# A gated linear attention with two MLPs: prologue and chunks 1 to 4 in another order, with part of the work on GpSimd

**Trace summary.** One profiled execution on the slowest core, in us unless ns is written; L12 is line 12 of the kernel. 1 busy time (PEld: TensorE's weight loads), 2 busy tenths in 40 slices (PEclk: granted clock), 3 DMA queues, 4 the chain that ended last, 5 costly groups with the idle time before them and its releaser, 6 DMA issues.

```text
span 1148.5 us, 24631 instructions
## 1 busy us (share of the span) xinstructions
PE 1096.1 (95%) x9922; PEld 999.8 (87%) x9922; DVE 675.6 (59%) x1013; ACT 660.4 (58%) x1310; POOL 270.2 (24%) x301
## 2 busy tenths in 40 slices
PE   5767899999999999999999999999999999999998
PEld 3657789999999999999999998888888888888887
DVE  6888989989898988988995013432222222222212
ACT  7779888888888888988884355312222122121211
POOL 1002324434444443444345551000000000000000
PEclk7889999999999999999999999999999999999999
DMA  4322232221221222122211143100000000000000
GB/s 153 122 84 71 71 83 65 75 63 46 63 63 44 63 79 75 44 77 64 64 29 28 36 153 124 55 28 28 29 28 20 9 28 28 1 28 1 28 1 28
DMA packets 42896, 62.54 MB, mean 54 GB/s; under 512 B 3872, under 2 KB 36256, under 8 KB 42400
## 3 DMA queue, kind: packets, MB, share of 16 engines
q1 hardware_dynamic: 42784, 60.97, 16.9%
HBM read 46.77 MB, written 14.16 MB: 53 GB/s over the span
## 4 chain that ended last, share of the span: by engine, by line
PE 72%; DVE 10%; ACT 9%; issue 6%; DMA 1%; SPq 0%; POOL 0%; DVEq 0%; ACTq 0%; POOLq 0%
PE bank L1586 9%; PE bank L1587 9%; PE bank L1585 9%; PE bank L1609 4%; PE bank L1605 4%; PE bank L1607 4%; PE bank L1474 4%; PE bank L1476 4%; PE bank L1475 4%; PE bank L1494 4%; PE bank L1498 4%; PE bank L1496 4%; DVE QN L1144 2%; PE bank L1393 2%; PE bank L1412 2%
## 5 line engine op out<-in xcount | busy, mean ns | idle before, releaser
L1281 DVE TENSOR_TENSOR prod<-bank,silu 128x512 f32<-128x512 f32 x72 | 49.8, 691 | 291.5 <-PE bank L1587 282.3
L923 ACT ACTIVATE silu<-bank 128x512 f32<-128x512 f32 x60 | 35.9, 598 | 269.6 <-PE bank L1587 269.6
L558 POOL CAST ghi<-rg 128x384 fp32r<-128x384 f32 (+1 forms) x144 | 97.4, 677 | 385.1 <-ACT rg L762 384.6
L560 POOL TENSOR_TENSOR glo<-rg,ghi 128x384 fp32r<-128x384 f32 (+1 forms) x144 | 165.3, 1148 | 11.5
L1474 PE MATMUL bank<-xhi,win_hi 128*128 128x384 f32 (+1 forms) x432 | 142.5, 330 | 5.1 <-ACT rg L759 2.9
L1494 PE MATMUL bank<-ghi,wout_hi 128*128 128x384 f32 (+1 forms) x432 | 139.7, 323 | 1.8 <-POOL glo L560 0.8
L1476 PE MATMUL bank<-xhi,win_lo 128*128 128x384 f32 (+1 forms) x432 | 138.7, 321 | 0.0
L1475 PE MATMUL bank<-xlo,win_hi 128*128 128x384 f32 (+1 forms) x432 | 138.4, 320 | 0.0
L1498 PE MATMUL bank<-ghi,wout_lo 128*128 128x384 f32 (+1 forms) x432 | 137.9, 319 | 0.0
L1496 PE MATMUL bank<-glo,wout_hi 128*128 128x384 f32 (+1 forms) x432 | 137.6, 319 | 0.0
L759 ACT ACTIVATE rg<-bank 128x384 f32<-128x384 f32 (+1 forms) x144 | 65.2, 453 | 72.3 <-PE bank L1476 71.7
(11 more groups left out here) (154 smaller groups left out, 2591.8 us busy)
## 6 DMA issues: line engine op xcount, KB each, us to landing
gates_sb<-in_gates SPq DMA_DIRECT2D x48, 192.0 KB, 2.5
qk_sb<-in_qk SPq DMA_DIRECT2D x24, 384.0 KB, 3.5
v_sb<-in_v SPq DMA_DIRECT2D x24, 192.0 KB, 3.5
xT_scratch<-yT SPq DMA_DIRECT2D x48, 96.0 KB, 2.0
x<-y1T_scratch SPq DMA_DIRECT2D x6, 768.0 KB, 4.5
out<-o_sb SPq DMA_DIRECT2D x5, 768.0 KB, 3.5
xin<-xT_scratch SPq DMA_DIRECT2D x6, 576.0 KB, 4.9
y1T_scratch<-y1s SPq DMA_DIRECT2D x6, 576.0 KB, 3.8
```

What stands on the lines that cost most here:

```text
L560: pool.tensor_tensor(glo[:, g, 0:t], rg[:, j % 2, 0:t], ghi[:, g, 0:t].bitcast(F32), ALU.subtract)\
```

**Starting point.**

- median of 3 runs: 1152.7 us (1149.38 to 1153.3)
- profiled execution, and its span: 1150.09 us, 1148.5 us
- busy over the span: PE, DVE, ACT, POOL: 95%, 59%, 58%, 24%
- chain that ended last: PE, DVE, ACT, issue: 72%, 10%, 9%, 6%
- first near queries of chunks 1, 2, 3, 4 on VectorE: 26.77, 48.02, 69.32, 95.98 us
- diagonal copies of chunks 1 and 2 on ScalarE: 1.71 us each

**Reference program.**

```python
mag = np.sqrt(a_re * a_re + a_im * a_im)
scale = np.minimum(mag, 0.999) / (mag + 1e-06)
a_re_n, a_im_n = a_re * scale, a_im * scale            # (B, H, S, D) = (4, 8, 768, 48)
for t in range(S):                                     # S_re, S_im: complex state, D x D per head
    new_re = ar * S_re - ai * S_im                     # ar, ai: the gates of step t
    new_im = ar * S_im + ai * S_re
    S_re, S_im = new_re + k_t v_t, new_im
    y[t] = q_t @ S_re
x = y as (3072, 384)
x = square(relu(x @ w_in)) @ w_out                     # 384 -> 2048 -> 384
out = (silu(x @ w_gate) * (x @ w_val)) @ w_out2        # 384 -> 1536 -> 384
```

**Change tried.** GpSimd subtracts as well as casts the three pieces of w_in, subtracts the first piece of w_out, copies the diagonal scores of chunks 1 and 2, and splits the first x. In the early chunks the signs come before the decays and y is copied out before the logarithms; in the prologue the sines come before the squares of chunk 2. The second piece of w_out is subtracted in chunk 4, one work of chunk 4 is dealt to chunk 3 and the others of chunk 4 to earlier slots, and the `keep_awake` products are put elsewhere, with more of them.

```diff
@@ -355,7 +355,7 @@
         STREAM += of_unit(NU - 1, WORKS[2:])
 
 
-        PACE = {1: (0,) * 11, 2: (0,) * 11, 3: (0, 0, 0, 0, 2, 2, 0, 0, 0, 0, 0), 4: (1,) * 10 + (0,), 5: (1,) * 11}
+        PACE = {1: (0,) * 11, 2: (0,) * 11, 3: (0, 0, 0, 1, 2, 2, 0, 0, 0, 0, 0), 4: (2,1,1,1,1,1,1,1,0,0,0), 5: (1,) * 11}
         SLOT, dealt = {}, 0
         for n in range(1, NC + 1):
             for i, count in enumerate(PACE.get(n, (1,) * 10 + (0 if n % 3 == 2 else 1,))):
@@ -450,7 +450,8 @@
                     sp.wait_ge(s_wlo, max(i - 1, 0))
                     sp.dma_start(staged(stage1, i, dims), src).then_inc(s_wst[i % 2], 16)
                 else:
-                    sp.wait_ge(s_wlo, i)
+                    if i > KT3:
+                        sp.wait_ge(s_wlo, i)
                     sp.dma_start(stage_out[:, :, :], src).then_inc(s_ost, 16)
 
             load_gates(0, 0, 1)
@@ -543,12 +544,45 @@
             pool.memset(half_pi[:, :], math.pi / 2).then_inc(s_init, 1)
             pool.memset(minus_half_pi[:, :], -math.pi / 2).then_inc(s_init, 1)
 
-            for i in range(KT3):
+            def weight1(i):
                 src, hi, lo, dims = PIECES1[i]
-                pool.wait_ge(s_wst[i % 2], 16 * (i // 2 + 1))
-                if i == 1:
+                if i < KT3:
+                    pool.wait_ge(s_wst[i % 2], 16 * (i // 2 + 1))
                     pool.wait_ge(ev["theta"], 1)
-                pool.tensor_copy(hi, staged(stage1, i, dims)).then_inc(s_whi_in, 1)
+                    x = staged(stage1, i, dims)
+                    pool.tensor_copy(hi, x).then_inc(s_whi_in, 1)
+                    pool.wait_ge(s_whi_in, i + 1)
+                else:
+                    pool.wait_ge(s_whi_out, 1)
+                    x = stage_out[:, :, :]
+                pool.tensor_tensor(lo, x, hi.bitcast(F32), ALU.subtract).then_inc(s_wlo, 1)
+
+            def own_quarters(n):
+
+                pool.wait_ge(ev["pY"], n - 1)
+                pool.wait_ge(ev["sel"], NB * n)
+                for q in range(NQ):
+                    pool.tensor_copy(AT[quarter(q), :, quarter(q)], near_sb[quarter(q), :, :]).then_inc(ev["own"], 1)
+
+            def split_first_x():
+                pool.wait_ge(mlp1["xin"], 16)
+                x, hi, lo = (b[:, :, 0:tokens(0)] for b in (xin, xhi, xlo))
+                pool.tensor_copy(hi, x).then_inc(mlp1["xhi"], 1)
+                pool.wait_ge(mlp1["xhi"], 1)
+                pool.tensor_tensor(lo, x, hi.bitcast(F32), ALU.subtract).then_inc(mlp1["xlo"], 1)
+
+            for i in range(KT3 - 1):
+                weight1(i)
+            pool.wait_ge(s_wlo, KT3 - 1)
+            own_quarters(1)
+            pool.wait_ge(ev["own"], NQ)
+            weight1(KT3 - 1)
+            pool.wait_ge(s_wlo, KT3)
+            own_quarters(2)
+            pool.wait_ge(ev["own"], NQ * 2)
+            weight1(KT3)
+            pool.wait_ge(s_wlo, KT3 + 1)
+            split_first_x()
 
             def high_low(u, j):
 
@@ -841,34 +875,29 @@
             def early_chunk(n):
 
                 inverse(n + 1)
+                signs(n + 1)
                 end_decays(n + 1)
                 decays(n + 1)
                 block_decays(n + 1)
                 angle(n + 1)
-                signs(n + 1)
+                if n + 1 == KT3:
+                    weight1(n + 1)
+                works(n, 3)
+                squares(n + 2)
                 if n == EARLY:
-                    split_x(0)
-                squares(n + 2)
+                    weight1(n + 1)
                 works(n, 4)
-                if n < EARLY:
-                    far_halves(n)
-                    far_quarters(n)
+                far_halves(n)
+                far_quarters(n)
                 sines(n + 1)
                 works(n, 5)
+                real_size(n + 2)
+                if n < EARLY:
+                    log_tables()
+                evac_y(n)
                 if n == EARLY:
-                    far_halves(n)
-                    far_quarters(n)
-                else:
-                    own_quarters(n)
-                if KT3 <= n + 1:
-                    weight1(n + 1)
-                real_size(n + 2)
-                if n == EARLY:
-                    evac_y(n)
-                log_tables()
+                    log_tables()
                 log_size(n + 2)
-                if n < EARLY:
-                    evac_y(n)
                 magnitudes(n + 2)
                 corrections(n + 2)
                 evac_Q(n + 1)
@@ -887,17 +916,17 @@
             signs(1)
             log_tables()
             decays(1)
-            end_decays(1)
             block_decays(1)
             trig_tables()
+            sines(1)
             squares(2)
             real_size(2)
-            sines(1)
             log_tables()
+            end_decays(1)
             log_size(2)
+            evac_Q(1)
             magnitudes(2)
             corrections(2)
-            evac_Q(1)
             evac_K(1)
             for n in range(1, NC + 1):
                 if n == EARLY:
@@ -1083,13 +1112,8 @@
 
             def weight1(i):
                 src, hi, lo, dims = PIECES1[i]
-                if i < KT3:
-                    dve.wait_ge(s_whi_in, i + 1)
-                    x = staged(stage1, i, dims)
-                else:
-                    dve.wait_ge(s_whi_out, i - KT3 + 1)
-                    x = stage_out[:, :, :]
-                dve.tensor_tensor(lo, x, hi.bitcast(F32), ALU.subtract).then_inc(s_wlo, 1)
+                dve.wait_ge(s_whi_out, i - KT3 + 1)
+                dve.tensor_tensor(lo, stage_out[:, :, :], hi.bitcast(F32), ALU.subtract).then_inc(s_wlo, 1)
 
             def near_queries(n, distances):
 
@@ -1172,6 +1196,8 @@
                 near_queries(n, (1,))
                 if nxt:
                     low_gates(n + 1)
+                if n == PLAIN:
+                    weight1(n)
                 near_queries(n, (2, 3))
                 far_keys(n)
                 if nxt:
@@ -1214,26 +1240,20 @@
                 ratio(n + 1)
                 far_queries(n)
                 phases(n + 1)
-                to_start(n)
-                if n == EARLY:
-                    split_x(0)
                 select_near(n)
                 wrap(n + 1)
+                to_start(n)
                 scale_qk(n + 1)
                 if n == EARLY:
                     own_quarters(n)
                 msq(n + 2)
                 rotate(n + 1)
-                if n == 1:
-                    weight1(2)
-                if KT3 <= n + 1:
-                    weight1(n + 1)
                 decay_state(n)
                 state(n)
                 capped(n + 2)
-                k_end(n + 1)
                 denominator(n + 2)
                 log_gates(n + 2)
+                k_end(n + 1)
                 rotate_end(n + 1)
 
             msq(1)
@@ -1246,14 +1266,12 @@
             dve.tensor_copy(masks_sb[:, :], yT[:, 0, :]).then_inc(s_masks, 1)
             dve.wait_ge(s_masks, 1)
             ratio(1)
-            weight1(0)
             dve.wait_ge(s_init, 5)
             phases(1)
             wrap(1)
             scale_qk(1)
+            rotate(1)
             msq(2)
-            rotate(1)
-            weight1(1)
             capped(2)
             denominator(2)
             log_gates(2)
@@ -1533,40 +1551,57 @@
                     transposes_Q(n + 1)
                     transposes_K(n + 1)
 
-            def keep_awake(count):
+            def keep_awake(count, bank=4):
 
                 for i in range(count):
-                    nc.tensor.matmul(banks[4][:, 0:3 * P], run_sum, sums_r[:, 0:3 * P], start=True, stop=True)
+                    nc.tensor.matmul(banks[bank][:, 0:3 * P], run_sum, sums_r[:, 0:3 * P], start=True, stop=True)
 
             def early_chunk(n):
                 gate_sums(n + 1)
                 block_sums(n + 1)
                 scores_near(n)
+                if n == EARLY:
+                    pe.wait_ge(ev["expG"], n + 1)
+                    keep_awake(6)
+                works(n, 3)
                 scores_far(n)
                 phase_sums(n + 1)
+                if n == EARLY:
+                    pe.wait_ge(ev["DTev"], 2 * (n + 1))
                 if n < EARLY:
                     pe.wait_ge(ev["expG"], n + 1)
                     keep_awake(6)
                     pe.wait_ge(ev["thw"], n + 1)
                     keep_awake(4)
-                    pe.wait_ge(ev["kG"], n + 1)
-                    keep_awake(4)
-                works(n, 4, 5)
+                for kind, j, u in works_of(n, (4, 5)):
+                    work_at(kind, j, u)
+                    if kind == "up":
+                        keep_awake(3, 1)
                 outputs(n)
                 state(n)
                 transposes_Q(n + 1)
                 transposes_K(n + 1)
+                if n < EARLY:
+                    pe.wait_ge(ev["mag"], n + 2)
+                    keep_awake(4)
 
             pe.wait_ge(s_init, 2)
```

(9 more changed lines are left out.)

**Forecast.** VectorE was taken to bound the changed stretch; prologue 2, chunk 1 2, chunk 2 2, chunk 3 3 and clock 1 us gained, chunk 4 1 us lost: 9 us off 1152.7, given as 1143.5 us (1137 to 1150).

**Effect.** Change in run time: +0.49%.

The kernel after took 1157.45 us (1155.7 to 1158.4), against 1152.78 us for the kernel before in the same comparison: a ratio of 1.0049, 95% interval 1.0035 to 1.0064, so about 0.5% slower. (The ratio is of the runs; the quotient of the two medians is 1.0041.

A forecast was written before the change was run, and what follows sets the result against it.

The forecast's parts named there:

- take back most of what VectorE saves: Early stretch: long GpSimd subtractions and VectorE hinder each other, cancelling most of VectorE's saving; products 2.62 us against 1.89.
- The estimate by columns: GpSimd: 256 columns take 0.73 us, so a subtraction of 2048 columns should take about 5.8 us.
- the prologue 2 us sooner: Prologue, ahead of chunk 1: claimed to end 2 us sooner.
- Chunk 1 was to gain 2 us: Chunk 1: claimed a gain of 2 us.
- chunk 2 was to gain 2: Chunk 2: claimed a gain of 2 us.
- the 3 forecast: Chunk 3: claimed a gain of 3 us.
- the 1 us forecast for the moved subtraction: Chunk 4: claimed 1 us later because the second w_out piece's subtraction moves there.
- the work from chunk 4 on to be dealt as before: From chunk 4 on: work dealt as before, so a gain by then should reach the end almost whole.
- ScalarE's wait for the next gates: Chunks 1 and 3: waits of 2.91 and 4.32 us should nearly vanish, as signs free the buffer before the decays.
- ScalarE's copies: ScalarE: claimed to lose two sets of diagonal copies at 1.71 us each.
- the better clock: TensorE, granted as little as 0.54 of its clock from 15 to 75 us: a better clock was to gain 1 us.
- The strongest rival: GpSimd's some 24 us of subtractions cost VectorE more than saved, late x delays far scores: about 1157 us; slower 0.08.

The follow-up runs named there:

- the kernel of the experiment: Kernel after with w_in subtractions back on VectorE, plus the third w_in piece's load issued after chunk 3's gate loads: 1150.08 us against 1150.3, ratio 0.9989.

**Why the prediction was wrong.**

**The outcome and its cause.** A faster kernel was forecast, 1143.5 us (1137 to 1150), and it came out slower, 1157.45 against 1152.78 us (ratio 1.0049, 1.0035 to 1.0064). The main cause is the subtraction of w_in on GpSimd: with these three instructions back on VectorE and everything else changed, the kernel took 1150.41 us against 1150.98, the same as before within its interval (ratio 0.9993, 0.998 to 1.0005), and with them alone on GpSimd and nothing else changed (but for a wait of the first cast) it took 1159.06 us against 1150.98 (ratio 1.0063, 1.0041 to 1.0085).

**The step that failed.** The prediction said that GpSimd's work would take back most of what VectorE saves. It took back far more. VectorE was rid of three subtractions of 2.29 us, one of 1.76 us and one of 0.95 us, 9.6 us in all. By the trace, eight of its instructions grew by 4.33, 1.69, 4.30, 1.57, 3.47, 3.23, 0.63 and 1.63 us, 20.9 us in all, where they met a long GpSimd instruction. The prediction had a row of this: in the kernel before three products had grown from 1.89 to 2.62 us beside a subtraction of 256 columns. It took the row as a tax on the sum of the work, and not as what the runs show, a VectorE instruction that waits until the GpSimd instruction has ended. With 2048 columns that wait is 4.3 us, for an instruction of 0.55 us. The Trainium skill, SBUF — State Buffer, section SBUF: two separate sides, has it as a rule: of a VectorE instruction with two inputs in SBUF and a GpSimd one that reads SBUF, whichever starts first has the port pair that the engines share for its whole instruction, and the other is blocked. The trace agrees, 4.89 us on GpSimd beside 4.88 us on VectorE. The run with the subtraction in eight pieces shows that the unit is the instruction: the same product took 1.09 us, but the pieces then took 8.08 us together in place of 4.89, and the kernel was still slower than before (ratio 1.0036, 1.0024 to 1.0049).

**The size of GpSimd's work.** The estimate by columns, 5.8 us for 2048, was too high: the trace shows 4.52 to 5.09 us, the longer ones perhaps with a wait for VectorE inside. The Trainium skill, GPSIMD Engine Reference, section Elementwise — side-by-side cycle accounting, gives 4497 ns for a tensor_tensor add of 2048 fp32 columns, and 2293 ns on VectorE; the trace agrees, 4.52 us at the least and 2.29 us. A better size would not have saved the forecast.

**Where it hit.** The sum (whose terms, 9 us off 1152.7, make 1143.7 us) put the prologue 2 us sooner; by the start of the near queries of chunk 1, VectorE's first product for its scores, it ended 6.99 us later. GpSimd's first two pieces fall on the products and rotations of chunk 1, and the sum of squares of chunk 2 had been put behind the rotations. ScalarE so waited 8.84 us for it, and the logarithms of chunk 2 followed late. With the pieces on GpSimd in the old order the prologue lost 4.79 us (near queries at 31.56 us in place of 26.77); how much of the other 2.2 us is due to the sum of squares was not tested. Chunk 1 was to gain 2 us and took 0.78 us longer, as the cast and the subtraction of the third piece held two instructions for 5.0 us; chunk 2 was to gain 2 and gained 0.31. Chunk 3 gained 2.61 us of the 3 forecast, and chunk 4 lost 1.29 us, near the 1 us forecast for the moved subtraction. That these two come close is not shown to be more than luck: chunk 3 took one work more and chunk 4 one fewer, in other slots, though the prediction held the work from chunk 4 on to be dealt as before. What is lost by then does reach the end: 6.14 us at chunk 5 and 5.6 us in the span.

**The wait for the gates.** ScalarE's wait for the next gates was to vanish nearly, as the signs free the buffer sooner. It fell in chunk 2 (2.92 to 0.94 us) and in chunk 3 (4.32 to 1.58 us), but grew in chunk 1 (2.91 to 5.13 us). The signs were no longer the limit there: the gates were loaded at 37.06 us, as soon as VectorE had taken the ratio of the gates at 36.99, where before, at 33.29 us, they had waited for the signs, which ended at 33.26. But with that the load came close behind the 1 MB piece of w_in, 3.27 us after it in place of 6.49, and took 5.81 us from its issue to the squares in place of 2.88. Chunk 2 shows the same behind a piece of w_out, 6.29 us in place of 2.89; its squares came 9.59 us after its near queries in place of 8.07, and the wait for the gates is shorter because ScalarE now casts that piece first, for which it waits 2.25 us itself. With the subtractions on VectorE, issuing the gates ahead of the 1 MB brought the squares from 36.05 to 33.63 us; the kernel's time did not move measurably by it (1150.08 us, ratio 0.9989, 0.9973 to 1.0006).

**What the rest is worth.** Without the GpSimd subtractions of w_in the rest brought nothing measurable, although the sum had counted on the waits, on ScalarE's copies and on the clock as well. One part of the answer is the up product (the first MLP's first matrix product) that the change puts ahead of the far scores of chunk 3, on which that chunk's phase sums follow. With every long subtraction on VectorE it stood waiting for the split of x, ran at half the clock and held the phase sums up by 4.05 us in the execution traced, one of the slower ones. Dealing the works as before took the kernel from 1150.22 us (ratio 0.9993) to 1146.97 us (ratio 0.9964, 0.9951 to 0.9978), with chunk 3 at 23.60 us in place of 27.56 and chunk 4 at 26.54 in place of 27.51. In the kernel after itself this cost is not seen: there the up product ends at 83.24 us, before the far scores' inputs are ready at 84.07, since VectorE is late. The other terms, the better clock among them (0.68 in place of 0.54 between 15 and 30 us), were not tried one by one.

**The strongest rival.** The prediction named it: GpSimd's subtractions cost VectorE more than they save, about 1157 us. The first half is what happened, and the time is nearly the one measured, though the prediction gave no working for it. Its second half, a late x that holds up the far scores, is not what the trace of the kernel after shows: x came at 81.85 us, and the far scores waited 0.89 us for VectorE's products. The weight was wrong: slower got 0.08, though the rows for it were the ones the sum itself leaned on.

**What to carry to other kernels.**

Work moved from VectorE to GpSimd is not free parallel work where both read SBUF: price it by the longest single instruction, because a VectorE instruction on the critical chain can wait for all of it (4.3 us here, to save 2.29 us). Look at what stands on VectorE when GpSimd's instruction will start, and keep long ones for stretches where VectorE reads PSUM or idles (not tried here as a whole); cutting them into pieces spreads the loss but does not remove it. And when a wait for a load is to be cut by freeing its buffer sooner, read first what the queue is moving ahead of it.

**What the runs showed of the hardware that was not expected.**

- GpSimd's casts, with one input, hold VectorE as well: a rotation of 0.95 us took 2.64 us beside a cast of 2.22 us, and a one-input clamp of 0.36 us took 1.93 us beside a cast of 2.30 us. VectorE instructions that read PSUM did not lengthen: 0.56 us beside the cast that began at 12.64 us, as in the kernel before, and 0.54 us for a copy of the state in the middle of the third piece in eight instructions, where a sum of the same width, with its inputs in SBUF, took 1.08 us in place of 0.55.
- Taking turns costs both sides: eight pieces of 256 columns took 8.08, 9.51 and 8.73 us on GpSimd, against 4.52 to 5.09 us for one instruction of 2048. Some of that is the cutting itself: eight times the 0.73 us of such an instruction alone is 5.8 us, an estimate.
- TensorE was granted half its clock, the 1.2 GHz level, from 77 to 83 us (0.50) after it had waited 2.42 us ahead of the first up product, though it was busy for 5.97 of these 6 us. In the kernel that runs the far scores first it was granted 1.00 in the same window. What else differs there was not tested.
- A load of the gates took 5.81 us from its issue to its use when it was issued 3.27 us behind a load of 1 MB, and 2.88 us when it was issued 6.49 us behind; issued ahead of it, in the kernel of the experiment, 3.52 us.
